# Reordering the weight loads, the weight stores and the work that feeds them in the first expert phase of an attention and MoE kernel

## The diff under test

In each step `u` of the first phase the queue's order becomes: load w1 of unit `u+2`, store w1 of `u+2`, store the w2 sums of `u`, load w2 of `u+2`, store w2 of `u+1`. It was: store the sums of `u-1`, store w2 of `u`, store w1 of `u+1`, load w1 of `u+2`, load w2 of `u+1`. POOL works in the order w1 sums, w1 residues, w2 sums, w2 residues; it was w1 sums, w2 residues, w1 residues, w2 sums. On ScalarE the rounding of the w2 sums and of the w1 sums goes ahead of that of w2.

```diff
@@ SyncE, in the loop over u
                 n = u + 1
-                if 1 <= u <= U_M:
-                    keep_s2(u - 1)
-                if 0 <= u < U_M:
-                    keep_w2(u)
-                if n < U_M:
-                    keep_w1(n)
-                if u == KEEP_GATES_AT:
-                    keep_gates()
...
                 if own_w1(u + 2) and make_s_at(u + 2) == u:
                     load_w1(u + 2)
-                if u >= 0 and n < U and not is_fast(n):
+                if u == -1:
+                    keep_w1(0)
+                if u + 2 < U_M:
+                    keep_w1(u + 2)
+                if 0 <= u < U_M:
+                    keep_s2(u)
+                if u + 2 < U_M:
+                    load_w2(u + 2)
+                if n < U_M:
+                    keep_w2(n)
+                if u == KEEP_GATES_AT:
+                    keep_gates()
+                if U_M <= n < U and not is_fast(n):
                     load_w2(n)
@@ POOL, in the loop over u (v_ = u + 1, n = u + 2), after make_s(n)
                 if v_ == 0:
 
                     split_s_lo(n)
-                if v_ < U and not is_fast(v_):
+                    split_w2_lo(0)
+                    make_s2(0)
+                elif v_ < U_M:
+                    if own_w1(n):
+                        split_s_lo(n)
+                    make_s2(v_)
                     split_w2_lo(v_)
-                if own_w1(n):
-                    split_s_lo(n)
-                if v_ < U_M:
-                    make_s2(v_)
+                else:
+                    if v_ < U and not is_fast(v_):
+                        split_w2_lo(v_)
+                    if own_w1(n):
+                        split_s_lo(n)
@@ ScalarE, in the loop over u (n = u + 1)
+                if 0 <= u < U_M:
+                    split_s2(u)
+                    if own_w1(n + 1):
+                        split_w1_s(n + 1)
                 if n < U and not is_fast(n):
                     split_w2(n)
                 if here_e:
                     elu_hi(u, E12, H12, c12[u % 2][:, :])
-                if own_w1(n + 1):
+                if u >= U_M and own_w1(n + 1):
                     split_w1_s(n + 1)
-                if 0 <= u < U_M:
-                    split_s2(u)
```

## The program it belongs to

```python
# attention: 4 batches, 8 heads, 576 tokens, head size 64; half of the heads local, half strided
x = attention(q, k, v)                      # reshaped to 2304 tokens x 512
P = sinkhorn(exp(x @ w_gate - max))         # 8 steps over 2304 tokens x 8 experts
out = 0
for e in range(8):                          # F = 1024
    out += P[:, e:e+1] * (np.maximum(x @ w1[e], 0) @ w2[e])
h = out @ w_in                              # 512 x 2048
return elu(h) @ w_out                       # 2048 x 512
```

## Baseline

| what | before |
| --- | --- |
| time, median of 3 runs | 2274.8 us |
| time of the profiled execution | 2278.2 us |
| its span | 2276.3 us |
| PE busy | 2045.5 us (90%) |
| DVE busy | 1635.8 us (72%) |
| POOL busy | 1526.4 us (67%) |
| ACT busy | 847.4 us (37%) |
| mean DMA rate over the span | 193 GB/s |
| PE busy in 500 to 760 us, in the first phase | 204.10 of 260 us, granted clock 0.87 |
| PE busy in 1640 to 1960 us, in a later expert phase | 317.34 of 320 us, granted clock 1.00 |

### Profiler output for the unedited kernel

The page is one execution under the profiler, slowest core; times in us unless marked ns, Lnnn a source line. Parts: engine busy times, 40 slices in busy tenths (PEclk is TensorE's granted clock), DMA queues, the critical chain, the costliest instruction groups (busy, mean ns, idle before and its releaser), DMA issues. The chain is left out here.

```text
span 2276.3 us, 32385 instructions
## 1 busy us (share of the span) xinstructions
PE 2045.5 (90%) x10993; PEld 1908.2 (84%) x10993; DVE 1635.8 (72%) x2434; ACT 847.4 (37%) x1618; POOL 1526.4 (67%) x1688
## 2 busy tenths in 40 slices
PE   8977878787778789999999998999999999989999
PEld 7866767676667678999999987889999999978898
DVE  5766656565555556688888876878888888778876
ACT  5852233222222222222222225652222222256775
POOL 5655566565556554777777787847877777869663
PEclk9998888889888889999999999999999999989999
DMA  9634655655555557677777762148777777722221
GB/s 154 125 118 166 230 185 198 219 207 209 203 213 215 201 211 249 221 247 260 253 254 258 251 224 75 56 141 267 261 245 254 256 251 262 237 65 66 89 69 56
DMA packets 257870, 439.47 MB, mean 193 GB/s; under 512 B 61898, under 2 KB 127852, under 8 KB 253612
## 3 DMA queue, kind: packets, MB, share of 16 engines
q1 hardware_dynamic: 255532, 434.55, 57.6%
q0 software_dynamic: 864, 2.36, 0.5%
q10 hardware_dynamic: 1312, 0.49, 0.1%
HBM read 315.11 MB, written 122.24 MB: 192 GB/s over the span
## 5 line engine op out<-in xcount | busy, mean ns | idle before, releaser
L1082 PE MATMUL psum<-x_hi_a,w_op 128*128 128x384 f32 x1296 | 442.8, 342 | 29.1 <-DVE c L1775 15.8
L840 POOL TENSOR_TENSOR h_op<-elu_all,h_op 128x384 fp32r<-128x384 f32 x359 | 362.4, 1028 | 141.3 <-ACT h_op L1412 141.3
L1085 PE MATMUL psum<-x_hi_a,w_op 128*128 128x384 f32 x1296 | 438.2, 338 | 0.0
L1084 PE MATMUL psum<-x_lo_a,w_op 128*128 128x384 f32 x1296 | 437.7, 338 | 0.0
L1156 PE MATMUL psum<-w_op,h_op 128*128 128x512 f32 x672 | 292.2, 435 | 118.4 <-DVE acc L1823 115.6
L1412 ACT ACTIVATE h_op<-elu_all 128x384 fp32r<-128x384 f32 x359 | 184.3, 523 | 570.3 <-POOL elu_all L835 204.9
L1703 DVE TENSOR_TENSOR xT<-psum,xT 128x768 f32<-128x768 f32 x248 | 234.9, 951 | 81.5 <-PE psum L1176 78.0
L1157 PE MATMUL psum<-w_op,h_op 128*128 128x512 f32 x672 | 285.1, 424 | 0.0
L1158 PE MATMUL psum<-w_op,h_op 128*128 128x512 f32 x672 | 284.2, 423 | 0.0
L1082 PEld LDWEIGHTS psum<-x_hi_a,w_op 128*128 128x128 f32 x1296 | 246.3, 190 | 41.8 <-DVE c L1775 19.5
L1156 PEld LDWEIGHTS psum<-w_op,h_op 128*128 128x128 f32 x672 | 141.3, 210 | 155.3 <-DVE acc L1823 125.4
(11 more groups left out here) (168 smaller groups left out, 4494.1 us busy)
## 6 DMA issues: line engine op xcount, KB each, us to landing
w_op<-kept_w SPq DMA_DIRECT2D x256, 512.0 KB, 4.9
w_op<-kept_w SPq DMA_DIRECT2D x128, 768.0 KB, 5.6
kept_w<-w_op SPq DMA_DIRECT2D x32, 1792.0 KB, 9.8
w_raw<-in_moe_w_dram SPq DMA_DIRECT2D x64, 512.0 KB, 10.5
kept_w<-w_op SPq DMA_DIRECT2D x32, 768.0 KB, 5.6
kept_w<-xT SPq DMA_DIRECT2D x48, 512.0 KB, 3.8
w_raw<-in_moe_w_in_dram SPq DMA_DIRECT2D x24, 512.0 KB, 3.4
w_raw<-in_moe_w_out_dram SPq DMA_DIRECT2D x24, 512.0 KB, 3.7
```

The lines of the kernel that those rows point to most:

```text
L840: pool.tensor_tensor(lo, seven_raw(q), hi.bitcast(f32), ALU.subtract).then_inc(sevens_lo, 1)
L1082: pe.matmul(d, wh[:, w, c, :], xh[:, c, :], start=(first and c == 0), stop=False, skip_group_check=more)
L1084: pe.matmul(d, wh[:, w, c, :], xl[:, c, :], start=False, stop=False, skip_group_check=more)
L1085: mm = pe.matmul(d, wl[:, w, c, :], xh[:, c, :], start=False, stop=(c == 1), skip_group_check=more)
```

## Timing with the edit

The kernel needs nearly the same time, 0.32% more.

| what | before | changed |
| --- | --- | --- |
| time, median of 7 runs each | 2273.15 us (2269.63 to 2277.59) | 2280.35 us (2276.1 to 2284.05) |
| profiled execution, its time | 2278.2 us | 2279.7 us |
| its span | 2276.3 us | 2277.9 us |

The changed kernel is slower: the ratio is 1.0032, 95% interval 1.0019 to 1.0045, some 7 us. The two profiled executions stand only 1.6 us apart: that of before took 2278.2 us, longer than any of its 7 timed runs. It was already 2.9 us behind when POOL began the first sum of unit 1 (123.87 us against 120.94).

A forecast was written before the change was run, and what follows sets the result against it. The first phase was taken as bound by a loop through one w1 load: 1.3 us for 0.5 MB more, less 0.2, gave rounds of 22.5 to 23 us, +20 to +35 us over some 30 rounds; 2297 us, range 2243 to 2325.

The forecast's parts named there:

- less 0.2 for the earlier start: First-phase round: data flow from about 8.9 us after landing, against 9.1, taking 0.2 us off the added 1.3 us.
- 21.84 us a round: First phase before the change: time between two landings of the first-layer (w1) load, 407.36 to 429.20, in the step shown.
- The later phases keep their order.: Phases after the first: claimed to keep their order; no time was given for them.
- The loop through the w1 load: First phase: bound from landing to landing, about 9.1 us until stores flow, then 12.7 us of transfers.
- The terms on POOL: First-phase step: 2.79 us of w2 work leaves, about 1.1 lost waiting for ScalarE; w1 store at 8.3 us, not 10.6.
- The way to the other side: First-phase queue: gap closes, down load hides in stores, earlier w1 store gains over 1 us a round; near 2240 us; faster 0.28.
- The gap between stores and loads: First-phase queue: about 1 us a round between stores and loads, which might close when they alternate.

## Review

### Why the prediction was wrong

A round is here the time from one landing of a w1 load to the next; the means are over 28 rounds of the first expert phase, units 3 to 31, in one profiled execution of each kernel. The seam is the stretch from the landing of w1 of unit 31, the last of the phase, to unit 34, the third of the second expert phase.

**The outcome and its cause.** The changed kernel is slower by 0.32% (1.0019 to 1.0045), 2280.35 us against 2273.15. The main cause is the seam. In the new order of the queue the loads that bring the second phase's first w1 operands stand behind the store of unit 30's w2 sums, which waits for VectorE in the middle of the step; they are issued 29.3 us after the landing of w1 of unit 31, where it was 13.5. PE waits 8.9 us for them, and 6.2 us more for the next load, which stands behind the store of unit 31's sums. The seam grew from 81.2 to 92.3 us. With only those last stores put back behind the loads the kernel took 2263.5 us, ratio 0.9954 (0.9942 to 0.9967): the loss turned into a gain. All six kernels that were measured agree: with the new order at the seam it is 92.3, 92.2 and 93.8 us; with the old one, or the stores put back, 81.2, 83.3 and 76.6 us.

**The forecast of 2297 us, 24 us slower than measured for before.** It was to come from a round longer by 0.7 to 1.2 us, some 30 times. The mean round didn't move: 23.07 us before, 23.06 us after. The side was right by luck: the loss came from a place that the forecast left out.

**The step that failed: "less 0.2 for the earlier start".** The longer round was a sum of two terms: 1.3 us more for the 0.5 MB that now pass ahead of the w1 load, less 0.2 us because the stores start earlier. The first term was near. From the issue of the first store to the next landing the mean is 15.57 us, where it was 13.96: 1.6 us more. The second was far too small. The first store is issued 7.49 us after the landing on average, where it was 9.11: 1.6 us earlier. The two cancel. The earlier start came out too small on both sides. For the changed kernel the w1 residues were counted with 3.80 us for four operations and took 2.89 on average, so their store could be issued at 7.5 us and not at 8.3. For the kernel before, the one round that was read has its first store at 8.69 us, 0.4 us before the mean.

**The base, "21.84 us a round".** That was read from this same round, the third shortest of 28; the mean is 23.07. It is short in both parts: its w1 load is issued 11.94 us after the landing, where the mean is 12.59, and lands 9.90 us after its issue, where the mean is 10.48. The forecast of 22.5 to 23 us for a changed round stands close to the measured 23.06 only because the short base and the missed gain cancel; the same two terms on the mean base would give 23.8 to 24.3 us (an estimate from 23.07 plus 0.7 to 1.2). Why the rounds of one kernel differ among themselves (21.48 to 25.38 us before) stays open.

**"The later phases keep their order."** Their instructions do, but the stores moved in the queue are those that the second expert phase's first loads stand behind. The prediction left this out, and it holds 11.1 us, more than all of the measured loss. It also left out the start of the phase, where the change gains 5.0 us (from unit 1 to unit 3: 62.8 us against 67.8); with the queue's order alone it is 63.8, with the engines' order alone 67.2, so the queue brings most of it. Start, rounds, seam and what follows add up to -5.0, -0.3, +11.1 and -1.2, together some +4.6 us. The timed difference is 7.2 us, with an interval of about 4.3 to 10.2; the sum lies inside it, and the rest is not explained.

**The loop through the w1 load.** That the first phase is bound by the way from one landing of w1 to the next was right, and the experiments show it. With the w1 load issued one place earlier, 10.6 us after the landing instead of 16.8, the round fell to 19.3 us and the kernel took 2169.4 us (ratio 0.9535). That all 4.6 MB now lie ahead of the landing was right too. Its consequence was too simple in one point, in the one round of the changed kernel that was read: the transfers do not run through. The w2 load is issued only when POOL has ended its step, 15.1 us after the landing, and the queue runs nearly dry before it: 253, 97 and 94 GB/s in three slices of 0.6 us. With the new order of the queue alone the kernel took 2336.0 us, with the engines' new order alone 2352.2 us. The mean round is 24.91 us with the first and 25.81 with the second. So the later place of the w1 load costs 1.8 us a round by itself, and the new order of the engines on top of it gives that back, with the w1 residues ready earlier.

**The terms on POOL.** The w1 residues, four operations in a row, took 3.80 us in the round read before the change and 2.82 in one round after it (3.81 and 2.89 on average over 28 rounds). The w2 residues went the other way, from 2.79 to 3.78 us (2.86 and 3.52 on average). Which operation VectorE runs beside them goes with it. In one round of the changed kernel, these two groups of VectorE run beside the w1 residues and beside the w2 residues:

```profile
558.04 2.06 DVE L1835 SCALAR_TENSOR_TENSOR acc<-psum,prob_eps,acc 128x512 f32<-128x512 f32 x3
...
566.03 2.63 DVE L1761 SCALAR_TENSOR_TENSOR h_op<-c,h_op 128x384 fp32r<-128x384 f32 x3
```

The first reads PSUM and one large operand in SBUF, the second reads two in SBUF, and POOL's four operations last 2.8 us beside the one and 3.8 beside the other. The Trainium skill says this in "SBUF — State Buffer", section "Who interferes with whom": a VectorE instruction with two inputs in SBUF contends with a GpSimd instruction that reads SBUF. The traces agree, but no run here moved VectorE's work alone, so the cause is read from the traces and not shown by an experiment.

**The way to the other side.** The gap between stores and loads was to close and end near 2240 us. It didn't close. A faster kernel lay near all the same, through the place of one load in the queue: 2169.4 us.

On the queue itself the Trainium skill says, in "DMA: Bandwidth & Descriptors", section "Two DMAs through the same engine are not ordered", that descriptors within one queue of one DMA engine start in order. In one round of the kernel with the earlier w1 load, that load lands 8.5 us after its issue. By an estimate from the DMA rate (333 GB/s over 11.48 us) 3.8 MB pass from the first store of that round to this landing, of which the load and the stores ahead of it are 3.4 MB. So most of what passed stood ahead of it, as the page would have it, and a part stood behind.

### What to carry to other kernels

When a queue is put "in the order in which data come to be ready", look for the one load that the next round waits for and give it the first place that its buffer allows; here that place was worth 3.8 us in each of 28 rounds, while the rest of the new order left the rounds as they were. Read a loop's length from its mean over all rounds before a difference of under 1 us a round is multiplied by 30. And follow a reordering over the end of its phase: what the next phase loads first stands behind the last stores, and a store that waits in mid-step holds back everything behind it.

### What the runs showed of the hardware

- The same POOL operation (residues of 128 by 256, four in a row) takes 2.8 us beside VectorE operations that read one large operand in SBUF, and 3.8 us beside some that read two; in the rounds shown the reordering moved this cost from one group to the other rather than saving it (the w1 and w2 residues had 3.80 and 2.79 us before, 2.82 and 3.78 after). That VectorE is the reason is not shown by a run of its own.
- TensorE's granted clock over 240 to 680 us was 0.87 in the changed kernel and 0.96 in the kernel whose rounds were shorter. PE was busy for 381.79 of the 440 us there with the w1 load one place earlier, and for 340.19 us in the changed kernel.
